# Attention with its two turns of x moved: one into the values' bank, one between scores and values

**Trace summary.** One profiled execution on the slowest core, in us unless ns is written; L12 is line 12 of the kernel. 1 busy time (PEld: TensorE's weight loads), 2 busy tenths in 40 slices (PEclk: granted clock), 3 DMA queues, 4 the chain that ended last, 5 costly groups with the idle time before them and its releaser, 6 DMA issues.

```text
span 1646.4 us, 27379 instructions
## 1 busy us (share of the span) xinstructions
PE 1601.4 (97%) x9680; PEld 1412.6 (86%) x9680; DVE 1298.2 (79%) x1934; ACT 826.6 (50%) x1736; POOL 603.5 (37%) x514
## 2 busy tenths in 40 slices
PE   9999988899999999999999999999999999999998
PEld 7766666689888889999999999989988999999998
DVE  6887788875888898878766878898889886776567
ACT  5777778863444444434433435445444453343333
POOL 5666778821333333511110025244323351011101
PEclk9999999999999999999999999999999999999999
DMA  4222343324355437553355365534654745333551
GB/s 121 74 68 86 91 124 111 93 75 169 134 201 202 145 133 252 172 176 104 125 186 191 111 235 170 195 138 157 217 180 143 258 150 173 119 95 133 172 173 68
DMA packets 92310, 243.68 MB, mean 148 GB/s; under 512 B 10160, under 2 KB 41008, under 8 KB 92176
## 3 DMA queue, kind: packets, MB, share of 16 engines
q1 hardware_dynamic: 92176, 241.94, 43.8%
HBM read 162.07 MB, written 79.82 MB: 147 GB/s over the span
## 4 chain that ended last, share of the span: by engine, by line
PE 70%; DVE 9%; issue 2%; ACT 1%; POOL 1%; DVEq 0%; ACTq 0%; POOLq 0%
PE mm_ps L1021 34%; PE mm_ps L1030 24%; PE mm_ps L1040 7%; DVE acc L1456 2%; DVE w_hl L1382 2%; DVE h_lo L1418 2%; DVE make_a L1414 1%; PE mm_ps L975 1%; PE sc_ps L962 1%; PE mm_ps L954 1%; PE sc_ps L1052 1%; PE sc_ps L1062 1%; PE sc_ps L996 0%; POOL w_raw L855 0%; ACT e_t L1139 0%
## 5 line engine op out<-in xcount | busy, mean ns | idle before, releaser
L1021 PE MATMUL mm_ps<-in_hi,w_hl 128*128 128x448 f32 x2016 | 591.8, 368 | 0.4 <-DVE ht L1439 0.4
L1030 PE MATMUL mm_ps<-h_hi,w_hl 128*128 128x448 f32 x1680 | 496.3, 369 | 5.1 <-issue 3.0
L1021 PEld LDWEIGHTS mm_ps<-in_hi,w_hl 128*128 128x128 f32 x2016 | 378.6, 188 | 33.3 <-DVE w_hl L1382 0.7
L1021 PE MATMUL mm_ps<-in_lo,w_hl 128*128 128x448 f32 x1008 | 369.4, 366 | 0.0
L1030 PEld LDWEIGHTS mm_ps<-h_hi,w_hl 128*128 128x128 f32 x1680 | 315.5, 188 | 39.4 <-issue 12.2
L1030 PE MATMUL mm_ps<-h_lo,w_hl 128*128 128x448 f32 x840 | 307.8, 366 | 0.0
L1456 DVE TENSOR_TENSOR acc<-mm_ps,acc 128x1344 f32<-128x1344 f32 (+1 forms) x142 | 217.1, 1530 | 51.5 <-PE mm_ps L1030 51.2
L855 POOL TENSOR_TENSOR w_s<-w_raw 128x384 f32<-128x384 f32 x80 | 95.4, 1208 | 423.2 <-DMA w_raw<-in_w 330.0
L1176 ACT ACTIVATE w_hl<-w_raw 128x384 fp32r<-128x384 f32 (+1 forms) x360 | 175.9, 503 | 94.6 <-PE mm_ps L1030 64.6
L1382 DVE TENSOR_TENSOR w_hl<-w_raw,w_hl 128x384 fp32r<-128x384 f32 (+1 forms) x360 | 221.2, 620 | 0.5 <-ACT w_hl L1176 0.3
L1021 PEld LDWEIGHTS mm_ps<-in_lo,w_hl 128*128 128x128 f32 x1008 | 189.5, 188 | 15.8
(11 more groups left out here) (119 smaller groups left out, 2315.6 us busy)
## 6 DMA issues: line engine op xcount, KB each, us to landing
w_raw<-in_w SPq DMA_DIRECT2D x76, 768.0 KB, 5.3
w_kept<-w_hl SPq DMA_DIRECT2D x140, 384.0 KB, 3.4
w_hl<-w_kept SPq DMA_DIRECT2D x140, 384.0 KB, 4.2
qk<-in_qkv SPq DMA_DIRECT2D x23, 448.0 KB, 4.0
acc<-xres SPq DMA_DIRECT2D x6, 1344.0 KB, 10.1
qt_raw<-in_q_t SPq DMA_DIRECT2D x24, 224.0 KB, 3.0
v<-in_qkv SPq DMA_DIRECT2D x24, 224.0 KB, 2.6
xnrm<-st_n SPq DMA_DIRECT2D x24, 224.0 KB, 1.9
```

The source lines that it names most:

```text
L1021: last = nc.tensor.matmul(bank(q), w[a][:, c * P:(c + 1) * P], x[:, k, c], start=k not in ONTO and c == 0 and p == 0, stop=c == HC - 1 and ...
L1030: last = nc.tensor.matmul(bank(q, d), w[a][:, d * P:(d + 1) * P], form(x, k)[:, m], start=k not in SUMMED_ONTO and m == 0 and p == 0, stop ...
```

**Starting point.**

| | us |
|---|---|
| median of 3 executions | 1647.9 |
| lowest and highest | 1640.45, 1650.29 |
| the profiled execution's own time | 1648.16 |
| its span in the profile | 1646.4 |
| TensorE matmul busy | 1601.4 (97%) |
| VectorE busy | 1298.2 (79%) |
| ScalarE busy | 826.6 (50%) |
| GpSimd busy | 603.5 (37%) |

**Reference program.**

```python
def _attn_ref(q, k, v, g_q, g_k):          # q, k, v: (4, 12, 448, 64) float32
    def rmsnorm(x, g):
        rms = np.sqrt(np.mean(x * x, axis=-1, keepdims=True) + 1e-06)
        return x / rms * g
    q_n, k_n = (rmsnorm(q, g_q), rmsnorm(k, g_k))
    scale = 1.0 / np.sqrt(q.shape[-1])
    scores = scale * np.matmul(q_n, k_n.transpose(0, 1, 3, 2))
    scores = scores - np.max(scores, axis=-1, keepdims=True)
    attn = np.exp(scores)
    attn = attn / (np.sum(attn, axis=-1, keepdims=True) + 1e-09)
    return np.matmul(attn, v).astype(np.float32)

def _moe_ref(x, g_ln, w_ch1, w_ch2):       # x: (4, 448, 768), w_ch1: (768, 3072)
    mu = np.mean(x, axis=-1, keepdims=True)
    var = np.mean((x - mu) ** 2, axis=-1, keepdims=True)
    xn = (x - mu) / np.sqrt(var + 1e-06) * g_ln
    ch = np.maximum(xn @ w_ch1, 0.0) @ w_ch2
    return (x + ch).astype(np.float32)

def _moe2_ref(x, U, V, w_ch1, w_ch2):      # U: (448, 32), V: (32, 448)
    h = x.transpose(0, 2, 1) @ U @ V
    u = x + h.transpose(0, 2, 1)
    ch = np.maximum(u @ w_ch1, 0.0) @ w_ch2
    return (u + ch).astype(np.float32)
```

**Change tried.** The plain turn of a pair moves from the end of the pair's last step to the next step, between its scores and its values, and takes its place in the alternation of the two scratch banks ahead of that step's turns of exponentials; ScalarE copies it out in the same step. The normalised turns move to a pair's first step, where they no longer use a scratch bank but the bank of that pair's values, after K has been read from it and before the values are written; two new semaphores, `beside_done` and `beside_free`, keep the order. One normalised turn, at step 58, stays in a scratch bank. GpSimd and ScalarE normalise x two steps ahead of its turn. In a pair's last step VectorE computes the low part of the next K before the maximum and no longer after it.

```diff
--- before.py
+++ after.py
@@ -424,6 +424,7 @@
         s_done, max_done, nb_done, exp_done, val_done = (
             sem(n) for n in ("s_done", "max_done", "nb_done", "exp_done", "val_done"))
         te_done = sem("te_done")
+        beside_done, beside_free = sem("beside_done"), sem("beside_free")
         et_free = [sem(f"et_free{i}") for i in range(2)]
         edn_done, rinv_done, xnat_done, stat_done, aggr_done, var_done, rstd_done, norm_done = (
             sem(n) for n in ("edn_done", "rinv_done", "xnat_done", "stat_done", "aggr_done", "var_done", "rstd_done",
@@ -443,15 +444,15 @@
 
 
         def xt_pair(n):
-            t, i = divmod(n - 7, NI)
+            t, i = divmod(n - 8, NI)
             return t if i == 0 and 0 <= t < NP_ else None
 
 
 
         XN_AT = {}
-        for b, (first, order, ats) in enumerate(((33, (0, 1, 2, 3, 4, 5), (0, 4, 8, 12, 16, 20)),
-                                                 (57, (0, 3, 1, 2, 4, 5), (0, 1, 4, 8, 12, 16)),
-                                                 (81, (0, 1, 2, 3, 4, 5), (0, 4, 8, 12, 16, 19)))):
+        for b, (first, order, ats) in enumerate(((32, (0, 1, 2, 3, 4, 5), (0, 4, 8, 12, 16, 20)),
+                                                 (56, (0, 3, 1, 2, 4, 5), (0, 2, 4, 8, 12, 16)),
+                                                 (80, (0, 1, 2, 3, 4, 5), (0, 4, 8, 12, 16, 20)))):
             for c, at in zip(order, ats):
                 XN_AT[first + at] = PB * b + c
         xn_no = {t: k for k, t in enumerate(list(XN_AT.values()) + list(range(NP_ - PB, NP_)))}
@@ -464,19 +465,28 @@
 
         turn_no = {}
 
+
+        beside_no, beside_in, beside_at = {}, {}, []
+
         def taken(*what):
             turn_no[what] = len(turn_no)
 
+        def beside(n, *what):
+            beside_no[what], beside_in[what] = len(beside_no) + 1, 4 + n // NI % 2
+            beside_at.append(n)
+
         for what, n in seq:
             if what == "step":
+                if xn_pair(n) is not None and n % NI == 0:
+                    beside(n, "n", xn_pair(n))
+                if xt_pair(n) is not None:
+                    taken("x", xt_pair(n))
                 if 0 <= n - 1 < N:
                     taken("e", n - 1, 0)
                     taken("e", n - 1, 1)
                 if n % NI == 2 and 1 <= n // NI <= NP_:
                     taken("v", n // NI - 1)
-                if xt_pair(n) is not None:
-                    taken("x", xt_pair(n))
-                if xn_pair(n) is not None:
+                if xn_pair(n) is not None and n % NI:
                     taken("n", xn_pair(n))
             if what == "prod" and ln3_pair(n - 2) is not None:
                 taken("n", ln3_pair(n - 2))
@@ -486,16 +496,23 @@
             return mm_ps[:, 4 + t % 2, :S]
 
         def scratch(*what):
-            return sc_ps[turn_no[what] % 2]
+            return mm_ps[:, beside_in[what]] if what in beside_no else sc_ps[turn_no[what] % 2]
+
+        def filled_of(*what):
+            return beside_done if what in beside_no else te_done
 
         def filled(eng, *what):
-            eng.wait_ge(te_done, turn_no[what] + 1)
+            eng.wait_ge(filled_of(*what), beside_no[what] if what in beside_no else turn_no[what] + 1)
 
         def empty_of(*what):
-            return et_free[turn_no[what] % 2]
+            return beside_free if what in beside_no else et_free[turn_no[what] % 2]
 
         def emptied(eng, *what):
-            eng.wait_ge(empty_of(*what), turn_no[what] // 2 + 1)
+            eng.wait_ge(empty_of(*what), beside_no[what] if what in beside_no else turn_no[what] // 2 + 1)
+
+
+        def beside_read(eng, n):
+            wait(eng, beside_free, sum(1 for at in beside_at if at < n))
 
 
         SUMS = (P5, P7, P6, P4)
@@ -912,10 +929,9 @@
                             squares(t + 2)
                         if i == 0 and t >= 1 and (t - 1) % PB == 0 and t > 1:
                             root_var((t - 1) // PB - 1)
-                        if i == 3:
-                            for u in (xn_pair(n + 1), xn_pair(n + 2)):
-                                if u is not None:
-                                    normalise(u)
+                        if i == 2:
+                            if xn_pair(n + 2) is not None:
+                                normalise(xn_pair(n + 2))
                         if i != 0:
                             for s, c, k in sum_made_at.get((what, n), ()):
                                 make_sum(s, c, k)
@@ -931,6 +947,12 @@
                 pe.wait_ge(const_ok, 2)
 
                 def empty_bank(*what):
+                    if what in beside_no:
+                        at = beside_at[beside_no[what] - 1]
+                        wait(pe, av_done, at // NI - 1)
+                        wait(pe, klo_done, min(at // NI + 1, NP_))
+                        wait(pe, beside_free, beside_no[what] - 1)
+                        return scratch(*what)
                     wait(pe, et_free[turn_no[what] % 2], turn_no[what] // 2)
                     return scratch(*what)
 
@@ -968,6 +990,7 @@
                     t, i = divmod(n, NI)
                     if i == 0:
                         pe.wait_ge(v_in[t % 2], 16 * (t // 2 + 1))
+                        beside_read(pe, n + 2)
                     for h in range(2):
                         emptied(pe, "e", n, h)
                     for c in range(NI):
@@ -994,7 +1017,7 @@
                     to = empty_bank(what, t)
                     for i in range(NI):
                         last = nc.tensor.transpose(to[:, i * TP:(i + 1) * TP], x_nat[:, t % 7, i], ident[:TP, :TP])
-                    last.then_inc(te_done, 1)
+                    last.then_inc(filled_of(what, t), 1)
 
                 def product(q):
                     kind, s, n, k = prods[q]
@@ -1008,6 +1031,7 @@
                                 pe.wait_ge(exp_done, 2 * (N - 1 + b // 2))
                             else:
                                 pe.wait_ge(av_done, NP_ - 5 + b)
+                                beside_read(pe, STEPS)
                         elif kind == "G" and k in ONTO or kind == "S" and k[1] == 0 and type(old) is int:
                             read_out(pe, old)
                         elif type(old) is tuple:
@@ -1085,6 +1109,8 @@
                             score(n)
                         if 1 <= n <= 2:
                             warm((7, 6)[n - 1])
+                        if xt_pair(n) is not None:
+                            turn_x("x", xt_pair(n))
                         if 0 <= n - 2 < N:
                             value(n - 2)
                         for h in range(2):
@@ -1094,8 +1120,6 @@
                             turn_k(n // NI + 1)
                         if n % NI == 2 and 1 <= n // NI <= NP_:
                             turn_values(n // NI - 1)
-                        if xt_pair(n) is not None:
-                            turn_x("x", xt_pair(n))
                         if xn_pair(n) is not None:
                             turn_x("n", xn_pair(n))
                     if what == "prod":
@@ -1256,8 +1280,8 @@
                 for what, n in seq:
                     if what == "step":
                         t, i = divmod(n, NI)
-                        if xt_pair(n - 1) is not None:
-                            keep_x(xt_pair(n - 1))
+                        if xt_pair(n) is not None:
+                            keep_x(xt_pair(n))
                         if xn_pair(n - 1) is not None:
                             keep_norm(xn_pair(n - 1))
                         for s, c, k in high_made_at.get((what, n), ()):
@@ -1272,8 +1296,8 @@
                             keep_values(t - 1)
                         if i == 0 and t + 1 < NP_:
                             q_high(t + 1)
-                        if xn_pair(n + 1) is not None:
-                            normalise(xn_pair(n + 1))
+                        if xn_pair(n + 2) is not None:
+                            normalise(xn_pair(n + 2))
                         continue
                     if what == "prod" and (at := mix_of(n)):
                         mixing(*at)
@@ -1499,10 +1523,10 @@
                 for what, n in seq:
                     if what == "step":
                         t, i = divmod(n, NI)
+                        if i == 3 and t + 1 < NP_:
+                            k_low(t + 1)
                         if n < N:
                             maximum(n)
-                        if i == 3 and t + 1 < NP_:
-                            k_low(t + 1)
                         if 0 <= n - 1 < N:
                             copy_e(n - 1)
                         if i == 0 and t + 1 < NP_:
```

**Estimate beforehand.** TensorE was taken to bound attention, waiting mostly for x's scratch bank. Of at most 19.5 + 3.3 = 22.8 us removed, half was to return, so 1648 - 11 = 1637 us, 8 times in 10 between 1628 and 1647 us.

**Effect.** New time over old: 0.995, so faster.

The kernel after takes 1638.95 us (median of 14 executions, 1632.77 to 1640.42) and the kernel before 1646.37 us (median of 14 by its side, 1640.45 to 1650.29). The ratio is 0.995 with a 95% interval of 0.9939 to 0.9962, so 6 to 10 us are gained; the two medians lie 7.4 us apart. The forecast was 1637 us, between 1628 and 1647.

The account below looks back on a forecast made before the run.

Parts of the forecast that it names:

- TensorE sets the pace of attention: Attention: TensorE sets the pace; x's turn waits 33 times for its scratch bank, 19.5 us, all on the path.
- At most 22.8 us: Attention, TensorE: upper bound of the gain, 19.5 us of scratch bank waits plus 3.3 us of waits for K's low part.
- a load on the maximum: Pair's last step, VectorE: K's low part goes ahead of the maximum, in a step that lost the turn that lengthened it.
- Half comes back: Attention: VectorE keeps 0.19 us slack a step; half of 22.8 us returns as waits for maximum, exponential or copies, 11 us gained.
- The strongest way to the other side: Attention: packed ScalarE and VectorE make TensorE wait 0.3 us at exponentials' turns in 96 steps, 29 against 22.8 us: 1654 us.

Follow-up runs that it names:

- run 583: No follow-up run, but a verb and a count: 583 matmuls in 120 us, 1500 to 1620 us, in the slower profile of the kernel after.

**Why the prediction was right.**

The kernel gained 7 to 8 us of 1646 (ratio 0.995, 0.9939 to 0.9962; 1638.95 against 1646.37 us), because TensorE no longer waits for a PSUM bank when it turns x: that wait was 19.5 us in 300 us of attention and is gone. Half of it came back at one place, because VectorE was then too late with its copy of the exponentials: TensorE's wait for that copy rose from 5.1 to 15.2 us.

*TensorE sets the pace of attention, and the waits for x's bank lie on the path.* Right. The last scores of attention start 8.75 us earlier in the profiles (at least 7 us of it the change, since a stretch at a lower clock can have cost the kernel before the rest), and the products behind them take as long as before (1305.7 and 1305.0 us). With only the normalised turn moved into the bank of the values, the kernel took 1636.94 us, 0.996 of before as timed by its side: this part is most of the gain, and executions do not tell it from the whole (0.9941 to 0.9978 against 0.9939 to 0.9962). The Trainium skill says in "Perfetto Trace Analysis", section "Optimization Strategy", that a gap which repeats on the engine that should be saturated can mean that there is not enough SBUF or PSUM for the next tile. By that the trace agrees: a gap of 0.71 us repeated in every pair in the middle of attention while two scratch banks served the turns of exponentials, of values and both of x, and it vanished when the normalised turn of x got a bank that lay unused at that time.

*At most 22.8 us: 19.5 us of waits for the bank and 3.3 us for K's low part.* Right as a bound, and the waits went as said (to 0 and 0.6 us). But the two terms are not independent of each other. The plain turn and its wait had covered the time in which VectorE makes K's low part, which the next scores need. Moved alone, the plain turn made the kernel slower, 1655.07 us, 1.006 of before, with 16.0 us of waits for K's low part where there had been 3.3 (and up to 8.5 us of its profile lost to a lower clock). With K's low part put back behind the maximum the changed kernel lost all its gain (1.0006 of before, 19.7 us of that wait). K's low part ahead of the maximum is worth nothing in the kernel before (1.0002). The prediction saw it as 3.3 us and as a load on the maximum; it is what makes the plain turn's move possible.

*Half comes back because VectorE has 0.19 us of slack in a step and an uneven load.* The engine was right, and the size in the main: 11 us were forecast to remain and 7.4 us did by the medians, so about two thirds came back and not half (10.1 us of it at the copies; the rest was not traced to one place). The half was a guess, and that the time came within 2 us of the forecast is in part luck: the forecast started from 1648 us, and by the side of the kernel after the kernel before took 1646.37 us. The picture of an even slack was wrong. 23.7 us of VectorE's idle time before the copies are still there after the change, while its idle time before the maximum fell from 14.5 to 0.9 us. It is late in some steps and idle in others. Taking about 1 us of VectorE's work out of each pair (a reduction that read 8 of each 64 values) moved the last scores 6.6 us forward in the kernel before (up to 1.7 us of that the clock) and 12.7 us in the kernel after, so that work held back the changed kernel at least about twice as much, and without it the change would have been worth 14.9 us. Two edits that take away none of that work bring as much together. With GpSimd computing the denominators' sums ahead of Q's inverse root and not behind it, a wait of VectorE of 14.0 us fell to 0.3 us and the kernel took 1631.56 us, 0.9911 of before. With the reduction of the squares also split over two steps, at two instructions and some 0.3 us more for VectorE in each pair, it took 1625.05 us, 0.9873 of before, against 0.988 with the lighter reduction. The Trainium skill, "Perfetto Trace Analysis", section "Optimizing Scalar/DVE Operations", says that where these engines are not saturated but cause bubbles on others, "breaking up instructions may allow work to be completed sooner". The runs agree: in the step compared, the copy of exponentials that TensorE waits for comes 3.06 us after the one before it and no longer 3.59 us.

*Where the gain came back.* The prediction did not say. Seven pairs at the start have only the plain turn; they gained 0.6 us in 92, since a pair takes 12.8 to 12.9 us there by VectorE's schedule whether TensorE waits for a bank or for the copy. With the lighter reduction it took 12.53 us in the kernel before, where the wait for the bank stayed, and 12.17 us in the kernel after. The last seven pairs, where VectorE also makes the products' inputs, gained 0.9 us in 103. The middle gained 7.2 us, of which up to 1.7 us is the lower clock in the kernel before. An attempt to move those inputs' low parts one step later cut the waits for the copy from 10.4 to 5.5 us but took 0.9963 of before, no better than the change. Stretches at a lower clock can have cost up to 5.1 us of its profile, and 3.8 us on average by the mean clock of its executions (0.9973 against 0.9996), so it stays open what it would bring without.

*The strongest way to the other side, 1654 us by new waits of 0.3 us a step.* It did not come: the waits at the turns of exponentials came to 1.9 us in all, and to 1.7 us before. A loss came only where the plain turn was moved alone (1655.07 us), and by another wait, that for K's low part.

**What to carry to other kernels.**

A wait for a buffer that repeats in each round is worth what the next engine's schedule leaves of it: before removing it, look at the round without that wait. Here seven pairs that had only the small wait, 0.34 us, already took about the 12.8 us that the change reached. Then read the second engine by steps and not by its sum: its idle time in one step does not pay for lateness in the next, and reordering and splitting work, on it and on the engine that feeds it, gained another 13 us where removing the bank wait had gained 7 to 8. And an instruction that seems to waste time may cover another's latency, so move the two together: here one move alone cost 10 us, and in the fastest version (1625.05 us), with the other in place, it was worth 4 to 6 us.

**What the runs showed of the hardware.**

TensorE's granted clock fell to half of full speed (1.2 of 2.4 GHz) inside attention in eight of the fourteen profiles, in neither of the two of the kernel after. Each of the fourteen falls in them came right behind a step in which TensorE was idle for long. In the kernel before, around 228 us (columns: us, busy time and count of PE, PEld, DVE, ACT and POOL, granted clock, share of DMA, GB/s):

```profile
226.00:228.00 2.00, 0.74 (x6) 0.56 (x8) 1.97 (x4) 0.78 (x3) 1.44 (x2) 1.00 0.93 311
...
228.00:232.00 4.00, 4.00 (x32) 3.08 (x31) 1.96 (x5) 1.82 (x6) 0.00 (x0) 0.58 0.41 147
```

TensorE was busy 0.74 of 2 us, and in the next 4 us it had a clock of 0.58; a group of values there took 1.76 us where it takes 0.99 us otherwise. So a wait can be paid twice. It need not be: in the kernel after TensorE was busy for 0.33 us from 240 to 242 us, and the clock stayed at 1.00. The time in such stretches times the missing share of the clock, the most that they can have cost, was 1.7 us in the kernel before, none in both profiles of the kernel after, 8.5 us where the plain turn alone was moved and 5.1 us where the inputs' low parts were. The Trainium skill, "TensorE: Matmul & The Clock Gate", Part 1, says that the clock is gated to half when the engine has been idle and released by activity; this trace agrees, with two levels, 0.50 from 229 to 232 us and 1.00 otherwise, a fall behind idle time, and a rise after TensorE had been busy for the whole of the stretch.

Two profiles of one and the same kernel, the kernel after, differed by 6.8 us of span with the clock at 1.00 in both. In the last product stage, 1500 to 1620 us, the slower and then the faster, with the same columns:

```profile
1500.00:1620.00 120.00, 120.00 (x583) 108.99 (x582) 85.49 (x104) 46.17 (x77) 16.40 (x16) 1.00 0.36 119
```
```profile
1500.00:1620.00 120.00, 120.00 (x594) 111.23 (x593) 87.26 (x103) 44.03 (x73) 16.41 (x16) 1.00 0.38 125
```

The same matmuls run 583 or 594 to the 120 us, 2% apart, and with no wait. All fourteen profiles fall in two groups, 1298.5 to 1300.8 us or 1304.8 to 1307.1 us behind the last scores, whatever was changed in attention. The executions timed side by side fall apart the same way: 1640.5 to 1641.6 and 1645.3 to 1650.3 us before, 1632.8 to 1634.6 and 1637.9 to 1640.4 us after. Like group against like, the medians lie 7.6 and 7.7 us apart, so the gain is not a matter of which group was hit more often. What causes the two groups is open. Their distance is as large as the effect studied here, which is why the experiments were read at the last scores as well as by their medians.
